# Extra zero products on TensorE in the head, one input load on ScalarE's queue, masks issued ahead of weights, and one token sum moved a fold step later

## The edit

Four edits. The k half of unit 0's load is issued from ScalarE's queue, behind the request for the activation table, and not from SyncE's third place. In the steps of the attention loop the placing of the masks is issued ahead of the load of early weights. In TensorE's head there are more products of zeros: six more before the first `score_max`, two ahead of each of the five others of unit 0 (into bank 1), one more ahead of `score_max(1, 1)`; `sides(3)` comes after the last `score_max` of unit 0. Last, one of the token sums goes from fold step 14 to fold step 15.

```diff
-        SUMS_STEP = (0, 0, 2, 3, 1, 2, 1, 1, 1, 3, 1, 3, 2, 3, 2, 3)
+        SUMS_STEP = (0, 0, 2, 3, 1, 2, 1, 1, 1, 3, 1, 3, 2, 3, 1, 4)
...
             sp.dma_start(CEN, centroids.rearrange("h c d -> (h c) d")).then_inc(ld_cen, 16)
-            load_qk(0)
+            sp.dma_start(RAWQK[:, 0, :, 0, :], q[0, 0].rearrange("(p n) d -> p n d", p=P)).then_inc(ld_qk[0], 16)
             load_qk(1)
...
+                if has(u + 3):
+                    place_masks(u + 3)
                 if u % 2 == 1 and u < 2 * EARLY_W - 2:
                     load_weights(sp, (u + 1) // 2, ld_w[(u + 1) // 2])
-                if has(u + 3):
-                    place_masks(u + 3)
...
             similarities(1)
-            keep_busy(3, 8)
+            keep_busy(3, 14)
             score_max(0, 0)
             similarities(2)
+            keep_busy(1, 2)
             score_max(0, 1)
+            keep_busy(1, 2)
             score_max(0, 2)
+            keep_busy(1, 2)
+            score_max(0, 3)
+            keep_busy(1, 2)
+            score_max(0, 4)
+            keep_busy(1, 2)
+            score_max(0, 5)
             sides(3)
-            score_max(0, 3)
-            score_max(0, 4)
-            score_max(0, 5)
             turn_maxima(0)
             score_max(1, 0)
             pe.wait_ge(sims_read, 3)
-            keep_busy(6, 5)
+            keep_busy(6, 6)
             score_max(1, 1)
...
             nc.scalar.preload_act_table_set("natural_log_exp_and_others")
+            nc.scalar.dma_start(RAWQK[:, 0, :, 1, :], k[0, 0].rearrange("(p n) d -> p n d", p=P)).then_inc(ld_qk[0], 16)
             act.wait_ge(ld_cen, 16)
```

## The computation

```python
# q, k, v: (2, 8, 768, 64); centroids: (8, 16, 64); all float32
q_assign = argmax(normed(q) @ normed(centroids).T)     # one of 16 clusters per token
k_assign = argmax(normed(k) @ normed(centroids).T)
scores = where(q_assign == k_assign, q @ k.T / 8, -1e9)
attn = exp(scores - max(scores)); attn = attn / (sum(attn) + 1e-9)
x = (attn @ v), heads side by side                     # (1536, 512)

h = x @ w_in                                           # (1536, 2048)
P = a0 + a1*h + a2*h**2 + a3*h**3
Q = 1 + |b0|*|h| + |b1|*h**2
x = (P / (Q + 1e-6)) @ w_out                           # (1536, 512)

out = ((x @ w1) * (x @ w2) @ w3) @ w_out2              # w1, w2: 512x1024; w3: 1024x1024
```

## The kernel as it stood

| what | value |
|---|---|
| measured time, median of 3 runs | 739.5 us (739.35 to 740.12) |
| the profiled execution's own time | 741.63 us |
| its span in the trace | 739.8 us |
| mean granted TensorE clock | 0.991 |
| TensorE matmuls busy | 726.2 us, 98% of the span |
| VectorE busy | 536.5 us, 73% |
| ScalarE busy | 433.0 us, 59% |
| GpSimd busy | 356.8 us, 48% |
| share of TensorE in the chain that ended last | 94% |

### Profiler output for the unedited kernel

How to read it: one execution, slowest core, us unless ns; L and a number is a source line. 1 busy time by engine, 2 the same in 40 slices (tenths; PEclk the granted TensorE clock), 3 DMA queues, 4 the chain that set the end, 5 groups by cost and what they waited for, 6 DMA issues and landing times.

```text
span 739.8 us, 13271 instructions
## 1 busy us (share of the span) xinstructions
PE 726.2 (98%) x5057; PEld 605.2 (82%) x5057; DVE 536.5 (73%) x863; ACT 433.0 (59%) x770; POOL 356.8 (48%) x266
## 2 busy tenths in 40 slices
PE   7899999999999999999999999999999999999998
PEld 6667777777767788888888888887889999999898
DVE  7888888888864577768677686775876656577983
ACT  4366667766656788877676676774443233234542
POOL 5068788787785646752222223440204466653032
PEclk9699999999999999999999999999999999999999
DMA  8234555545421352000000021103100110100111
GB/s 170 57 94 127 142 126 140 152 115 149 106 64 34 111 163 77 1 0 1 1 0 2 1 97 53 79 5 109 58 29 19 39 30 29 29 0 16 43 58 58
DMA packets 67023, 47.79 MB, mean 65 GB/s; under 512 B 30544, under 2 KB 59408, under 8 KB 66960
## 3 DMA queue, kind: packets, MB, share of 16 engines
q1 hardware_dynamic: 66960, 46.95, 23.1%
HBM read 28.35 MB, written 3.15 MB: 43 GB/s over the span
## 4 chain that ended last, share of the span: by engine, by line
PE 94%; DVE 3%; ACT 1%; DMA 1%; issue 1%; SPq 0%; POOL 0%; DVEq 0%; ACTq 0%
PE psum L1449 92%; PE psum L1454 1%; PE psum L769 1%; DVE psum L1978 1%; DVE OPS L1913 1%; DMA RAWQK<-in_k 0%; DMA BQS<-NMT 0%; DVE MROW L1978 0%; ACT P L1756 0%; PE psum L1527 0%; POOL G L573 0%; DVE psum L1946 0%; ACT OPS L1732 0%; ACT BQS L1732 0%; ACT OPS L1720 0%
## 5 line engine op out<-in xcount | busy, mean ns | idle before, releaser
L573 POOL TENSOR_TENSOR G<-TT,G 128x512 fp32r<-128x512 f32 x47 | 61.1, 1299 | 150.1 <-ACT G L452 150.1
L2143 POOL TENSOR_TENSOR PSUMS<-PSUMS,P 128x768 f32<-128x768 f32 x64 | 108.1, 1689 | 17.1 <-ACT P L1756 9.4
L1756 ACT ACTIVATE P<-psum 128x768 f32<-128x768 f32 x96 | 76.3, 809 | 47.5 <-PE psum L1449 47.2
L1978 DVE TENSOR_REDUCE psum<-psum 128x1 f32<-128x768 f32 x90 | 86.3, 959 | 20.9 <-PE psum L1449 19.9
L1449 PE MATMUL psum<-G,WSPLIT 128*128 128x512 f32 x360 | 86.8, 390 | 0.2 <-POOL G L573 0.2
L1449 PE MATMUL psum<-XT,WSPLIT 128*128 128x512 f32 x360 | 86.5, 389 | 0.0
L500 DVE SCALAR_TENSOR_TENSOR HH<-UU,ABSB,psum 128x512 f32<-128x512 f32 x48 | 35.9, 748 | 69.0 <-ACT TT L430 69.0
L1449 PEld LDWEIGHTS psum<-G,WSPLIT 128*128 128x128 f32 x360 | 67.3, 188 | 15.1 <-POOL G L573 0.9
L1449 PEld LDWEIGHTS psum<-XT,WSPLIT 128*128 128x128 f32 x360 | 67.6, 188 | 14.0
L1449 PE MATMUL psum<-P,V 128*32 128x194 f32 x1536 | 76.0, 332 | 0.1
L1449 PE MATMUL psum<-XT,SW 128*128 128x384 f32 x384 | 71.7, 334 | 0.0
(11 more groups left out here) (169 smaller groups left out, 1511.3 us busy)
## 6 DMA issues: line engine op xcount, KB each, us to landing
W3R<-in_moe_w SPq DMA_DIRECT2D x8, 512.0 KB, 3.7
RAWF<-in_moe_w SPq DMA_DIRECT2D x16, 256.0 KB, 3.2
RAWQK<-in_q SPq DMA_DIRECT2D x16, 192.0 KB, 3.2
RAWQK<-in_k SPq DMA_DIRECT2D x16, 192.0 KB, 3.7
BQS<-OPS SPq DMA_DIRECT2D x16, 192.0 KB, 2.8
OPS<-OPS SPq DMA_DIRECT2D x16, 192.0 KB, 3.0
V<-in_v SPq DMA_DIRECT2D x16, 192.0 KB, 2.7
XT<-XH SPq DMA_DIRECT2D x64, 48.0 KB, 2.0
```

Source lines behind the costliest of these rows:

```text
L573: nc.gpsimd.tensor_tensor(G[:, n % 2, 1, :], TT[:, n % 4, :], G[:, n % 2, 0, :].bitcast(F32), ALU.subtract).then_inc(g_lo, 1)
L1756: nc.scalar.activation(P32[:, (2 * u + n) % 4, :, 0:QS].rearrange("p (x y) n -> p x y n", x=2), score_banks(u, n).rearrange("p x (y n) -> ...
L1978: nc.vector.tensor_reduce(rows[:, n:n + 1], maxima_banks(u, n), AX.XY, ALU.max).then_inc(sm_free, 1)
L2143: nc.gpsimd.tensor_tensor(total, P32[:, (2 * u) % 4, :, 0:QS] if n == 1 else total, P32[:, (2 * u + n) % 4, :, 0:QS], ALU.add).then_inc(p_ ...
```

## A guess before measuring

TensorE, busy 98% of the span, was taken to set the time. Clock 2.2 us, k's load 0.3, token sum 0.6 and masks 0 sum to 3.1 us off 739.5: 736.5 us, range 734.8 to 739.0.

## On the chip

The edit hardly moved the run time (-0.18%).

| | before | after |
|---|---|---|
| median of 22 runs each | 739.56 us | 738.61 us |
| lowest to highest | 738.77 to 741.26 us | 737.02 to 739.52 us |
| ratio | 1 | 0.9982 (95% interval 0.9976 to 0.9989) |
| the profiled execution's own time | 741.63 us | 737.22 us |
| its span and mean granted clock | 739.8 us, 0.991 | 735.4 us, 1.0 |

The ratio is 1.3 us less (739.56 times 0.0018; 0.8 to 1.8 us by the interval); the two medians as such lie 0.95 us apart, inside the same interval. The two profiled spans differ by 4.4 us.

A forecast was written before the change was run, and what follows sets the result against it.

The forecast's parts named there:

- The token sum: In the fold: one token sum of 0.56 us, moved one step later, leaves the chain; 0.6 us gained.
- the clock term: In the head: added zero products keep TensorE at full clock instead of 0.50 after 18 us; 2.2 us together.
- VectorE paces the head until the maxima are turned: Head from 18 to 26 us: VectorE sets the pace, so full clock returns only about 0.4 us.
- The forecast of 2.1 us for it: Head from 26.77 us: the chain holds 5.05 us of TensorE at half clock; full clock takes 2.1 us less.
- Closing the hole: Ahead of the clock's fall: 12 more matmuls, 1.5 us, fill TensorE's 1.56 us wait for masks and delay nothing.
- the clock stays full: In the head: with the hole and the next ones closed by zero products, the clock is expected not to fall.
- k's queue: Start of the head: unit 0's k load can start earlier from a second queue; 0.3 us, from 0 to 0.9.
- Masks ahead of the weights: In the attention loop's steps: masks issued ahead of early weights end no visible wait; 0 us.
- The way to the other side: Head: clock falls anyway, added pairs make it about 4 us longer against 0.9 gained, 742.5 us; chance of slower 0.09.

The follow-up runs named there:

- TensorE's part alone: Only the added products of zeros and the later sides(3), against the kernel before: 738.75 us, ratio 0.9989 (0.9980 to 0.9998).

## Review

### Why the size of the gain was wrong and its direction right

**What was measured.** The change took the median from 739.56 to 738.61 us (ratio 0.9982, 0.9976 to 0.9989). The forecast was 736.5 us, a gain of 3.1 us against a measured one of 1.3 (0.8 to 1.8). Faster was right, and 738.61 lies inside the range of 734.8 to 739.0, but the gain is less than half of the forecast.

**The main cause.** The gain has two main parts of nearly equal size: in most executions TensorE keeps its full clock in the head, worth 0.84 us against the usual execution before, and one token sum of 0.56 us no longer delays the fold, worth 0.7 us. With the added products of zeros and the later turns of unit 3 alone the kernel was 0.8 us faster (ratio 0.9989, 0.9980 to 0.9998), and all 11 executions had a mean granted clock of 1.0; with the other three edits alone it was 0.9 us faster (0.9988, 0.9980 to 0.9997). The two traced parts add up to 1.5 us, inside the interval. The token sum was not run by itself: its 0.7 us are the difference of the fold's stretch between two traces with that edit and six without.

**The step that failed: the size of the clock term.** The prediction put 2.2 us on the full clock in the head, read from one profiled execution in which the clock was 0.50 from 18 to about 31.7 us. That execution took 741.63 us, 2.1 us above the median, and both numbers stood in the table. The same kernel profiled again at 739.70 us kept full clock until after 26 us and had it back by 30 us, some 3.5 us at half. Of 68 executions of it 50 were of that kind (mean clock 0.995 to 0.998, median 739.6 us) and 18 like the first profile (0.990 to 0.993, median 740.6 us). Against the profiled unusual one the term was not far off: from VectorE's first rest of q (the remainder that rounding leaves, this engine's first step on unit 0) to the first exponential it took 24.66 us and the kernel after 22.04, which is 2.6 us. Against the usual one, 22.87 us, it is 0.84 us (5.20 us less 4.36 in the part behind the turn of the maxima). Over many executions the unusual kind is only 1.0 us slower than the usual one by its median, so the profiled one was costly even for its kind; why is not shown.

**Where the clock is worth something.** The prediction said that VectorE paces the head until the maxima are turned, and gave 0.4 us to that part. Eight executions were traced: two of the kernel before, one of the kernel after, five of kernels with parts of the change. In seven of them this part took 17.67 or 17.68 us, with the pairs of zero products ahead of the maxima or without them, and at full clock in all seven: the pairs cost nothing. Only in the execution with the early fall did it take 18.66, so the half clock cost 0.98 us there and not 0.4; the chain of that profile lies on TensorE from 19.52 to 22.47 us, though the prediction had VectorE pace this stretch:

```profile
19.52 1.01 PE psum L1449 x2
20.53 1.28 PE psum L1454 x6
21.81 0.65 PE psum L1449 x2
```

From the turn of the maxima to the first exponential it took 4.35 and 4.36 us at full clock, 5.17 to 5.21 where half clock caught that part, and 6.00 in the first profile. The forecast of 2.1 us for it was 1.6 even there. At full clock TensorE waited 0.25 us for a row maximum of VectorE, which the half clock had hidden, and the eight matmuls that are not products of zeros took 1.75 us in the kernel after and not the 1.4 of the prediction.

**Closing the hole.** The prediction took the 1.56 us of idle time ahead of the first maximum for what started the fall. It is part of it: with the six products ahead of the first maximum alone, none of 11 executions had the mean clock of an early fall (0.990 to 0.993), but all 11 still lost the clock for a time (0.995 to 0.998), in the trace at 26 us, and the kernel took 739.36 us (0.9991, 0.9982 to 1.0000). Together with the pairs and the later turns of unit 3 all 11 showed 1.0. Which of those two does it was not tried; the idle time just ahead of the turn of the maxima is 0.74 us with both and 1.39 without, and it is the turns of unit 3 that now stand there. Nor does the filling hold the clock for certain: with the whole change six of 22 executions showed 0.998 (median 739.0 us, against 738.5 for the 16 at 1.0), and without any added product one of 12 showed 1.0. So "the clock stays full" held in 16 of 22. When half clock sets in is not fixed to the program: behind the same work it was 18 us in one execution and past 26 us in another. The Trainium skill states for the clock gate that what it watches by is free-running and "doesn't reset when your kernel starts" (TensorE: Matmul & The Clock Gate, Part 1, What's actually happening); the two traces agree with that, with the fall at 18 us in one and past 26 us in the other.

**k's queue.** The prediction gave 0.3 us, between 0 and 0.9, to the load of k for unit 0 from ScalarE's queue. With it alone the kernel took 739.45 us (0.9996, 0.9986 to 1.0006). The load is issued 1.1 us earlier, at 0.78 us and alongside the table load, but the ten zero products ahead of unit 0's turns last until about 5.2 to 5.7 us, and these become the next bound. In the five traces with the old queue TensorE waited for k behind them for 0, 0, 0.20, 0.35 and 0.72 us, 0.25 in the mean; in the three with the new queue it did not wait. That is about the forecast 0.3 us, but eight traces are few, and the times can't confirm it.

**The token sum.** Forecast 0.6 us for moving it one fold step later, measured in the traces 0.7: from the first fold product to the end 232.16 and 232.18 us with the edit, 232.82 to 232.95 without. This step held.

**Masks ahead of the weights.** Forecast 0; with the masks issued ahead of the early weights alone the kernel took 740.09 us, ratio 1.0004 (0.9996 to 1.0013). This held as far as it can be measured.

**The way to the other side.** The prediction feared that the clock would fall all the same and the pairs would cost 4 us. In none of the 22 executions of the kernel after was the mean clock under 0.998, and the pairs added nothing to the stretch they stand in, so this did not happen.

### What to carry to other kernels

Before a profile is used to size a term, set its own time beside the median: here it was 2.1 us above, and the term it showed was three times its usual size. Products of zeros cost nothing here where VectorE had the chain (17.68 us with them, 17.67 without), but they are worth only what the clock gives back in the stretch where TensorE has it. When a transfer is brought forward, look at what stands in front of its reader; here it was the zero products themselves.

### What was not expected of the hardware

- The same program fell to half clock at 18 us for some 13.7 us in one execution, and past 26 us for some 3.5 us in another. Over 68 executions of it the mean granted clock lay between 0.990 and 0.998.
- ScalarE's queue issued a load at 0.78 us while its table load ran from 0.75 us for 1.28 us: the one did not wait for the other.
- The first 20 zero matmuls took 4.06 to 4.64 us in eight traces (0.20 to 0.23 us each) where the profile lists the granted clock as 1.00, against 0.12 to 0.13 us each in the groups of zero matmuls at full clock from 12 us on. So in the first microseconds the listed clock does not tell the matmuls' speed.
- Executions of one kernel with the same clock still differ by over 1 us: with TensorE's part alone, 11 executions at a clock of 1.0 took 738.23 to 740.92 us. Attention alone took 474.1 to 475.1 us in the eight traces, in no relation to the edits. Part of that goes with how long TensorE waited there for the transfer of the row maxima: the stretch was 474.08 us in a trace without such a wait, 474.43 and 474.14 with 0.2 and 0.3 us of it, 474.76 with 0.4, 474.59 and 475.05 with 0.7, 474.96 with 1.1. The longest, 475.10 us, has 0.9 us of waits for which the profile shows no releaser. What makes that transfer late in some executions wasn't tried.
- The clock fell behind idle times of TensorE of 1.56 us (at 18 us, in one of two profiled executions with the same hole) and of 1.39 us followed by one short matmul and another 0.55 us (at 26 us).
